# Three and five sizes of unit in two expert layers, chosen for TensorE alone

## What was changed

The sizes of a unit become 384, 416, 448 in layer 1 and 256, 288, 320, 352, 384 in layer 2. TensorE alone has a body for each size; of layer 2 only the expand step is in these bodies, and one contract step with an optional third block follows them. VectorE, ScalarE and the transfers treat every unit at its full width (448 and 384), with one body for the first unit of an expert and one for later ones. An expert's rest comes after its large units. Row transfers are issued in three or two pieces, and those of the first unit ahead of the loop. The pads behind each expert's rows grow from 3 and 2 blocks to 4 and 3. Loops start on instruction fetch blocks. The plan holds sizes in steps of 32 rows, as one bit for each size.

```diff
+GRAIN = 2 ** GRAIN_BITS
+QUOTIENT_BITS = 12
...
-PACK_BITS = 5
+PACK_BITS = 12
+UNITS_AT, LARGES_AT, FIELD = 8, 4, 15
...
-    REG = N + 3 * P
+    REG = N + 4 * P
...
-    SIZES = ((SMALL, LARGE), (2 * P, 3 * P))
+    SIZES = ((3 * P, 3 * P + GRAIN, LARGE), (2 * P, 2 * P + GRAIN, 2 * P + 2 * GRAIN, 2 * P + 3 * GRAIN, 3 * P))
+    PAD_BLOCKS = (4, 3)
+    ROWS = SIZES[1][-1]
     SLICES = 8
...
-        def over_experts(engine, m, unit, before_units=None):
-
-
-            small_size, large_size = SIZES[m]
-            if before_units is None:
-                engine.wait_ge(plan_ready[m], 1)
-            with engine.Fori(0, E if before_units is None else E + 1) as e:
-                entry = e + 1 if before_units is None else e
-                both = engine.value_load(plan[m][0:1, 2, bass.ds(entry, 1)], min_val=0, max_val=PACK * (N // large_size + E + 1))
-                sizes = both & (PACK - 1)
-                u0 = both >> PACK_BITS
-                small = sizes & 1
-                larges = in_range(sizes >> 1, 0, N // large_size)
-                with engine.If(small > 0):
-                    unit(e, u0, small_size, 0, small, larges)
+        def packed_plan(engine, m, entry):
+
+            both = engine.value_load(plan[m][0:1, 2, bass.ds(entry, 1)], min_val=0, max_val=PACK * (N // SIZES[m][-1] + E + 1))
+            return both, both >> PACK_BITS, (both >> UNITS_AT) & FIELD, (both >> LARGES_AT) & FIELD
+
+        def over_experts(engine, m, first_unit, later_unit):
+
+
+            most = N // SIZES[m][-1]
+            engine.wait_ge(plan_ready[m], 1)
+            engine.addr_align(bass.FETCH_BLOCK_INSTRUCTIONS, max_nops=0)
+            with engine.Fori(0, E) as e:
+                both, u0, units, larges = packed_plan(engine, m, e + 1)
+                units = in_range(units, 1, most + 1)
+                first_unit(e, u0, units)
+                settle(engine)
+                with engine.If(units > 1):
+                    with engine.Fori(1, units) as j:
+                        later_unit(e, u0 + j, j, units)
+                        settle(engine)
                     settle(engine)
-                with engine.If(larges > 0):
-                    with engine.Fori(0, larges) as j:
-                        unit(e, u0 + small + j, large_size, j, small, larges)
+                settle(engine)
+
+        def sized_units(engine, m, sized, rest, before_units):
+
+
+            *sizes, large_size = SIZES[m]
+            most = N // large_size
+            engine.addr_align(bass.FETCH_BLOCK_INSTRUCTIONS, max_nops=0)
+            with engine.Fori(0, E + 1) as e:
+                both, u0, units, larges = packed_plan(engine, m, e)
+                with engine.If(units > 0):
+                    with engine.Fori(0, in_range(units, 1, most + 1)) as j:
+                        for i, size in enumerate(sizes):
+                            settle(engine)
+                            with engine.If(((both >> i) & 1) + j > larges):
+                                sized(e, u0 + j, size)
+                                settle(engine)
                         settle(engine)
-                if before_units is not None:
+                        with engine.If(larges > j):
+                            sized(e, u0 + j, large_size)
+                            settle(engine)
+                        rest(e, u0 + j, (both & 1) + j, larges)
+                        settle(engine)
                     settle(engine)
-                    with engine.If(e < 1):
-                        before_units()
-                        settle(engine)
                 settle(engine)
-
-        def in_first(engine, m, size, j, small, body):
-
-            if size == SIZES[m][0]:
+                with engine.If(e < 1):
+                    before_units()
+                    settle(engine)
+                settle(engine)
+
+        def if_last(engine, units, body):
+
+            settle(engine)
+            with engine.If(units < 2):
                 body()
-            else:
                 settle(engine)
-                with engine.If(j + small < 1):
-                    body()
-                    settle(engine)
-
-        def in_last(engine, m, size, j, larges, body):
-
-            settle(engine)
-            if size == SIZES[m][0]:
-                with engine.If(larges < 1):
-                    body()
-                    settle(engine)
-            else:
-                with engine.If(larges - j < 2):
-                    body()
-                    settle(engine)
-
-        def slices_at_once(size):
-            return 1 if size == SIZES[1][0] else 2
+
+        def at_end(e):
+
+            return (e + 1) >> (E.bit_length() - 1)
 
         def total_units(engine, m):
-            return engine.value_load(plan[m][0:1, 3, 0:1], min_val=0, max_val=N // SIZES[m][1] + E + 1)
-
-        def done(size, slot):
-            return SLOTS - slot if (slot + 1) * P == size else 1
+            return engine.value_load(plan[m][0:1, 3, 0:1], min_val=0, max_val=N // SIZES[m][-1] + E + 1)
 
...
-
-                def load_rows(size, first_row, f=f):
-                    blocks = size // P
-                    sp.dma_start(xs[:, 0:blocks - 1, :], rows_at(first_row, blocks - 1)).then_inc(f["xs_first"], 16)
-                    sp.dma_start(xs[:, blocks - 1:blocks, :], rows_at(first_row + size - P, 1)).then_inc(f["xs_second"], 16)
-
-                def unit_rows(e, u, size, j, small, larges, f=f):
+
+                def load_rows(first_row, f=f):
+                    sp.dma_start(xs[:, 0:2, :], rows_at(first_row, 2)).then_inc(f["xs_first"], 16)
+                    sp.dma_start(xs[:, 2:3, :], rows_at(first_row + 2 * P, 1)).then_inc(f["xs_second"], 16)
+
+                load_rows(0)
+
+                def first_rows(e, u, units, f=f):
                     we = e + E
-
-                    def pads_there():
+                    settle(sp)
+                    with sp.If(e > 0):
                         sp.wait_ge(pads_in[1], 16 * (e + 1))
                         settle(sp)
-
-                    settle(sp)
-                    with sp.If(u > 0):
-                        in_first(sp, 1, size, j, small, pads_there)
                         sp.wait_ge(f["residual"], u + 1)
                         settle(sp)
-                        load_rows(size, e * REG + j * SIZES[1][1] + small * (0 if size == SIZES[1][0] else SIZES[1][0]))
+                        load_rows(e * REG)
+                        wait_split(sp, we, 2)
                         settle(sp)
-                    with sp.If(u < 1):
-                        if size == SIZES[1][0]:
-                            sp.sem_inc(f["xs_second"], 16)
-                        else:
-                            sp.dma_start(xs[:, 2:3, :], rows_at(2 * P, 1)).then_inc(f["xs_second"], 16)
+                        load_w2(1, e)
                         settle(sp)
-
-                    def weights_of_next():
-                        with sp.If(e > 0):
-                            wait_split(sp, we, 2)
-                            settle(sp)
-                            load_w2(1, e)
-                        sp.wait_ge(f["xt"], KD)
+                    sp.wait_ge(f["xt"], KD)
+                    settle(sp)
+                    with sp.If(e < E - 1):
+                        e_next = within(e + 1, 1, E - 1)
+                        wait_split(sp, we + 1, 1)
                         settle(sp)
-                        with sp.If(e < E - 1):
-                            e_next = within(e + 1, 1, E - 1)
-                            wait_split(sp, we + 1, 1)
-                            settle(sp)
-                            load_w1(1, e_next)
-                            pad(e_next)
-
-                    in_first(sp, 1, size, j, small, weights_of_next)
-
-                over_experts(sp, 1, unit_rows)
+                        load_w1(1, e_next)
+                        pad(e_next)
+                        settle(sp)
+
+                def later_rows(e, u, j, units, f=f):
+                    settle(sp)
+                    sp.wait_ge(f["residual"], u + 1)
+                    settle(sp)
+                    load_rows(in_range(e * REG + j * SIZES[1][-1], 0, (E - 1) * REG + N))
+
+                over_experts(sp, 1, first_rows, later_rows)
                 last = total_units(sp, 1)
                 sp.wait_ge(f["residual"], last + 1)
                 settle(sp)
-                load_rows(SIZES[1][0], 0)
...
                 def take_mixed(next_u, s=s):
 
                     pe.wait_ge(s["xs_first"], 16 * (next_u + 1))
-                    pe.wait_ge(s["xs_second"], 16 * (next_u + 1))
                     for kd in range(KD):
-                        for slot in range(SLOTS):
+                        for slot in range(2):
                             pe.transpose(ps_take[kd][:, slot * P:(slot + 1) * P], xs[:, slot, kd * P:(kd + 1) * P], ident[:])
+                    pe.wait_ge(s["xs_second"], 32 * (next_u + 1))
```

(191 more changed lines are left out.)

106 lines of the change are left out of this document (42 added, 64 removed).

## The computation

```python
for t in range(S):
    state = f[:, :, t, :, None] * state + np.einsum('bhd,bhe->bhde', k[:, :, t], v[:, :, t])
    y[:, :, t] = np.einsum('bhd,bhde->bhe', q[:, :, t], state)
...
# layer 1
for e in range(E):
    mask = expert_idx == e
    h = np.maximum(x[mask] @ w1[e], 0.0)
    out[mask] = gate_w[mask, None] * (h @ w2[e])
...
# layer 2
do_compute = x @ w_skip > 0
xc = x[do_compute]
e_idx = np.argmax(xc @ w_gate, axis=1)
for e in range(E):
    mask = e_idx == e
    h = np.maximum(xc[mask] @ w1[e], 0.0)
    y[mask] = gate_w[mask, None] * (h @ w2[e])
out[do_compute] = xc + y
```

## The kernel as it stood

| what | value |
|---|---|
| median of 3 runs | 666.64 us (664.34 to 666.84) |
| the profiled execution's own time | 664.34 us |
| span of the profile | 664.4 us |
| TensorE matmul busy | 623.4 us, 94% |
| TensorE weight load busy | 585.3 us, 88% |
| VectorE busy | 433.3 us, 65% |
| ScalarE busy | 311.7 us, 47% |
| GpSimd busy | 171.2 us, 26% |

### Profiler output for the unedited kernel

One profiled execution on the slowest core, in us unless ns is written; L12 is line 12 of the kernel. 1 busy time (PEld: TensorE's weight loads), 2 busy tenths in 40 slices (PEclk: granted clock), 3 DMA queues, 4 the chain that ended last, 5 costly groups with the idle time before them and its releaser, 6 DMA issues.

```text
span 664.4 us, 15670 instructions
## 1 busy us (share of the span) xinstructions
PE 623.4 (94%) x4965; PEld 585.3 (88%) x4966; DVE 433.3 (65%) x959; ACT 311.7 (47%) x522; POOL 171.2 (26%) x204
## 2 busy tenths in 40 slices
PE   7999999999459999999999999994899999999996
PEld 6788888888359999999999999994899999999996
DVE  6887998998548484655565675744465556447742
ACT  3677677766223444343434444431553535436640
POOL 8312225334610023314131405053111010111111
PEclk9999999999669999999999999997899999999999
DMA  9999967751337072735252544611476455465610
GB/s 154 135 206 185 212 127 158 149 109 57 121 101 260 3 273 66 249 109 203 88 204 84 220 158 144 225 36 66 148 265 225 140 195 167 140 236 179 206 36 25
DMA packets 144186, 100.69 MB, mean 152 GB/s; under 512 B 106287, under 2 KB 135066, under 8 KB 144144
## 3 DMA queue, kind: packets, MB, share of 16 engines
q1 hardware_dynamic: 136976, 87.42, 49.0%
q0 software_dynamic: 7168, 12.73, 5.3%
HBM read 79.46 MB, written 30.08 MB: 165 GB/s over the span
## 4 chain that ended last, share of the span: by engine, by line
PE 80%; DVE 8%; issue 6%; POOL 4%; DMA 1%; ACT 1%; SPq 1%; POOLq 0%; DVEq 0%
PE bank_a L1042 8%; PE bank_a L1043 7%; PE bank_a L1044 7%; PE banks_y L1053 4%; PE banks_y L1051 4%; PE banks_y L1052 4%; PE bank_b L1042 3%; PE bank_b L1044 2%; PE bank_b L1043 2%; PE bank_b L828 2%; PE banks_y L898 2%; PE banks_y L906 2%; PE banks_s L1064 2%; PE banks_s L885 2%; PE bank_b L1051 2%
## 5 line engine op out<-in xcount | busy, mean ns | idle before, releaser
L1492 DVE TENSOR_TENSOR w_lo<-raw_w,w_hi 128x768 fp32r<-128x768 f32 x128 | 115.1, 952 | 33.3 <-ACT w_hi L1184 33.2
L1184 ACT ACTIVATE w_hi<-raw_w 128x768 fp32r<-128x768 f32 x128 | 99.1, 835 | 10.0 <-issue 10.0
L1042 PE MATMUL bank_a<-x_hi,w_hi 128*128 128x384 f32 (+2 forms) x288 | 97.7, 339 | 1.2 <-DVE x_lo L1850 0.7
L1043 PE MATMUL bank_a<-x_lo,w_hi 128*128 128x384 f32 (+2 forms) x288 | 95.5, 332 | 0.0
L1044 PE MATMUL bank_a<-x_hi,w_lo 128*128 128x384 f32 (+2 forms) x288 | 95.5, 331 | 0.0
L719 POOL DMA_INDIRECT sorted_rows<-row_send,slot_idx x32 | 34.0, 1061 | 202.7 <-DVE slot_idx L1839 195.3
L729 POOL DMA_INDIRECT out<-row_send,out_idx x24 | 23.9, 997 | 170.9 <-DVE row_send L1906 155.5
L1042 PEld LDWEIGHTS bank_a<-x_hi,w_hi 128*128 128x128 f32 x288 | 54.4, 189 | 5.9 <-issue 4.1
L1390 ACT ACTIVATE h_hi<-bank_a 128x384 fp32r<-128x384 f32 (+1 forms) x48 | 21.6, 450 | 73.0 <-PE bank_a L1044 73.0
L1043 PEld LDWEIGHTS bank_a<-x_lo,w_hi 128*128 128x128 f32 x288 | 54.4, 189 | 0.6
L1044 PEld LDWEIGHTS bank_a<-x_hi,w_lo 128*128 128x128 f32 x288 | 54.3, 188 | 0.7
(11 more groups left out here) (290 smaller groups left out, 1517.8 us busy)
## 6 DMA issues: line engine op xcount, KB each, us to landing
raw_w<-in_moe_w SPq DMA_DIRECT2D x30, 1536.0 KB
sorted_rows<-pad_row SPq DMA_DIRECT2D x8, 582.0 KB
raw_f<-in_f_logit SPq DMA_DIRECT2D x32, 144.0 KB
raw_k<-in_k SPq DMA_DIRECT2D x32, 144.0 KB, 3.7
raw_q<-in_q SPq DMA_DIRECT2D x32, 144.0 KB, 4.0
raw_v<-in_v SPq DMA_DIRECT2D x32, 144.0 KB, 3.5
xs<-sorted_rows SPq DMA_DIRECT2D x11, 388.0 KB, 4.4
xs<-sorted_rows SPq DMA_DIRECT2D x16, 194.0 KB, 3.2
```

The costliest lines, as they stand in the source:

```text
L1042: pe.matmul(bank, hi, x_hi[:, kd, 0:size], start=(kd == 0), stop=False)
L1043: pe.matmul(bank, hi, x_lo[:, kd, 0:size], start=False, stop=False)
L1184: act.activation(w_hi[:, sl, :], raw_w[:, sl, :], ACT.Copy).then_inc(w_split_hi, 1)
L1492: dve.tensor_tensor(w_lo[:, sl, :], raw_w[:, sl, :], w_hi[:, sl, :].bitcast(F32), ALU.subtract).then_inc(w_split_lo, 1)
```

## Timing with the edit

Change in run time: +9.0%.

The changed kernel takes 726.62 us (median of 4 runs, 721.85 to 727.24) against 666.20 us for the kernel before (4 runs): 1.090 times as long, with a 95% interval of 1.0866 to 1.0937. It is 60 us slower.

The account below looks back on a forecast made before the run. TensorE, over 90% busy, was taken to bound both expert layers. Savings of 3.9, 12 and 2.6 us against costs of 6, 1 and 1.5 us gave -10 us: 656.5 us, range 647 to 666; faster 0.77.

Parts of the forecast that it names:

- The step that failed: Unit starts on TensorE, up to four skipped bodies plus branches before the contract step and its third block: 0.4 us a unit, 6 us.
- The opposing case: On TensorE, each skipped body empties its queue and costs 0.6 us beyond it; forty skips 24 us, 673 us; slower given 0.12.
- Saved columns: Fewer moving columns on TensorE: 3.9 us less in layer 1, 12 us less in layer 2's expand products.
- First rows of layer 2 loaded ahead: Before layer 2's loop: loading its first rows ahead removes up to the 2.6 us TensorE waits for their transfer.
- Longer plans: Making the plan of unit sizes takes longer: adds 1 us.
- Full width on the other engines: Full-width copies on VectorE and ScalarE in shorter expand steps add 1.5 us.
- Rest of an expert last: New order of units within an expert: moves nothing, since each expert has one unit.

## Afterwards

### Why the prediction was wrong

The prediction was 656.5 us, some 10 us faster; it came out 60 us slower.

- **Main cause.** TensorE limits both layers, and its sequencer now takes longer to find the next body than the work already handed to the engine lasts. A boundary between units took 2.6 to 3.2 us of register and branch work, and the sequencer was 2.9 to 3.5 us ahead, so no gap was longer than 0.2 us. Now it takes 3.6 to 6.5 us, with 0.72 to 0.78 us for each skipped body, and 0.5 to 3.4 us of it show at each unit start; units of 256 and 288 rows in layer 2 show 1.0 to 1.9 us once more between expand and contract. Jumps over code that had not been fetched took 2.7 to 4.6 us each and made one gap of 10.4 us in layer 1 and one of 10.5 us in layer 2. Gaps inside the layers grew by 51.5 us.
- **The clock behind the gaps.** TensorE time at the lower level, 1.2 GHz, inside the layers grew from 0.9 to 44.5 us. Of this 11.9 us are the gaps themselves, and 32.6 us are busy. A product of 384 columns starts each 0.32 us there instead of 0.17, so about 46% of the busy part, some 15 us, is lost. The prediction had no term for this. By the distances between the starts of products, those with a gap hold 54.3 us more than before, those at the lower clock 14.9 us more, all others 2.2 us more, and the columns 10.8 us less: 60.6 us, which is the difference between the two spans.
- **The step that failed** is the one that priced the branches at 0.4 us a unit, 6 us in all. It took 0.25 us seen at one boundary with one skipped body as the price of a skip, when it was the end of a chain that was almost hidden: 3.1 us of records there, with 3.0 us of products handed out. The price is a threshold: the kernel before had used up its lead, so every further microsecond on this sequencer showed in full. With 2.1 us of increments alone added for each expert of the kernel before, it took 703.17 us instead of 665.45. With the increments taken out of the changed kernel's unit loops, it took 701.11 us instead of 726.6. With two bodies a layer instead of three and five, it took 690.07 us.
- **The opposing case** (each skipped body empties the queue and costs 0.6 us beyond it, 673 us) named the right mechanism and priced it at 24 us for forty skips; with the other terms of its own sum that makes 674.6 us, not 673. There are 48 skips, and one costs 0.72 us or more once its code is there; the first jumps, the register work around the skips and the clock were left out.
- **Saved columns.** In layer 1, two of three large units were expected to fit in 416 rows and did, 3.8 us. In layer 2, 400 rows were expected to go, 12 us, by sharing out the unused rows by hand. The sizes chosen shed 96 + 64 + 2 x 32 = 224, 6.7 us.
- **First rows of layer 2 loaded ahead**, expected to give up to 2.6 us: the 2.6 us wait for the transfer is down to 0.9 us, but the stretch between the layers is 23.6 us against 23.1, so nothing was won. The first product starts 3.9 us after the first transposes instead of 2.8.
- **Longer plans**, put at 1 us: the wait for the plan between the layers is 6.6 us against 6.3, and layer 1 begins no later than before (196.5 against 197.0 us).
- **Full width on the other engines** was put at 1.5 us and measured 1.9 us when done alone in the kernel before (667.31 against 665.45 us, with an interval from 0.2 to 3.2 us). The size held there; beside the shorter expand steps it was not measured.
- **Rest of an expert last** changes nothing here, as every expert has one unit in each layer. It was not tried on its own.
- **What stays open.** Fetching the code ahead of the units removed both long gaps but ended at 730.26 us, because the fetches delayed the start and the work between the layers, and the added arithmetic lengthened the other gaps. Whether the fetches can be hidden wholly was not tried. Without the loops' start on fetch blocks the kernel took 719.94 us; the intervals of the two overlap, so that the alignment costs time is not shown. With two bodies in the new structure 24.6 us remain over the kernel before. Its boundaries take 3.6 to 4.5 us of sequencer records where they took 2.6 to 3.2, which fits the gaps of 0.5 to 1.4 us at most of them; one long branch made 4.7 us more and one wait for VectorE 2.5 us. Which part of the new loops costs this was not taken apart further.

The Trainium skill, "Runtime: NRT & Kernel Launch", section "Instruction fetch mechanics", says that a taken branch to a page outside the fetched window forces a fetch before execution goes on. The branches of 2.7 to 4.6 us beside the blocks on q8 agree. The same section speaks of a window of two pages; in this trace no block was fetched for TensorE between 236 and 479 us while it looped over all of layer 1's bodies, so here more was held.

### What to carry to other kernels

Before choosing finer tile sizes by branches on the engine that limits, add up its sequencer's records between the last product of one tile and the first of the next, and compare this with how far the sequencer is ahead of the engine. Below that lead control is free, above it every register operation, increment and branch shows in full, and the idle time may cost clock on top. A chain of skipped bodies adds up (0.72 us and more for each here), and jumps over large bodies can cost code fetches the first time.

### What the runs showed of the hardware

- Where its code is there, a taken branch on TensorE's sequencer mostly takes 0.20 to 0.23 us, one that falls through 0.07 to 0.08 us, an increment of a semaphore 0.05 us and 0.15 us with the time until the next record.
- A jump to code not yet fetched takes 2.7 to 4.6 us in the units of the changed kernel, up to 6.1 us in the empty pass over all bodies and 6.2 us without the increments, while the 16 KB block itself takes 0.9 to 1.4 us on its queue.
- The sequencer of TensorE ran some 17 pairs of weight load and matmul ahead of the engine at the ends of units: 2.9 us where they are 384 columns wide (0.17 us each), 3.15 us at 416 and 3.5 us at 448. Between expand and contract of layer 2's first unit it was only 1.0 us ahead; there the expand step waits for h_lo in each block.
- Short gaps can cost clock, and not by their length alone: in the changed kernel the clock was at 1.2 GHz for 3.4 us at the end of or behind gaps of 3.4, 2.7 and 3.1 us and two of 1.9 us in layer 2, and one of 2.8 us in layer 1, while it stayed at 2.4 GHz behind gaps of 2.5 us in layer 1 and 2.0 us in layer 2.
